# An own softmax maximum for each piece, and a new order of the turns and the value visits

## The edit

There are four parts. Each piece of 576 scores has its own maximum, and its exps and its sum use that one; ScalarE computes for each piece the factor exp(own maximum - maximum of the row), VectorE weighs the pieces' sums with it, and GpSimd multiplies each piece with its factor times the reciprocal. The copy of the first turned bank stands behind the exps of the step and no longer ahead of them. The third bank's turns (the ninth key block, and the keys or queries of the next pair) are made in row halves: the lower half in its old place, the upper one at the start of the next step. A unit's values are taken in three visits of three key blocks and no longer in four of 2, 2, 2 and 3, and the queries' turns stand at other steps. A `...` marks what is left out.

```diff
     LAG = 4
-    PV_AT = [1, 2, 3, 4]
-    VISITS = [(0, 2), (2, 4), (4, 6), (6, 9)]
+    VISITS = [[(0, 3), (3, 6), (6, 9)], [(0, 3), (3, 6), (6, 9)]]
     K_AT = [0, 2, 4]
-    Q_AT = [1, 3, 6]
+    Q_AT = [3, 5, 7]
     TB = KB - 1
...
     def visits(step):
         for u in range(UNITS):
-            if step - LAG - unit_end(u) in PV_AT:
-                return [(u, PV_AT.index(step - LAG - unit_end(u)))]
+            if 0 < step - LAG - unit_end(u) <= len(VISITS[u % 2]):
+                return [(u, step - LAG - unit_end(u) - 1)]
         return []
+
+    def visits_through(u):
+        return sum(len(VISITS[i % 2]) for i in range(u + 1))
     k_d = k.rearrange("b (g two) (p t) d -> (b g) two p t d", two=2, p=PART)
     v_d = v.rearrange("b (g two) (p t) d -> (b g) p two t d", two=2, p=PART)
...
             def normalize(r):
                 pool.wait_ge(recip_done, r + 1)
-                pool.tensor_tensor(probs[r % N_P][:], probs[r % N_P][:],
-                                   recip[:, r % 4:r % 4 + 1].to_broadcast([PART, S]), ALU.mult).then_inc(p_ready, 1)
+                pool.tensor_tensor(factor[:, r % 2], shrink[:, r % 4], recip[:, r % 4:r % 4 + 1].to_broadcast([PART, 2]),
+                                   ALU.mult).then_inc(factor_done, 1)
+                pool.wait_ge(factor_done, r + 1)
+                pieces = probs[r % N_P][:].rearrange("p (a j c) -> p a j c", a=2, j=2)
+                by = factor[:, r % 2].unsqueeze(1).unsqueeze(3).to_broadcast([PART, 2, 2, PW])
+                pool.tensor_tensor(pieces, pieces, by, ALU.mult).then_inc(p_ready, 1)
             sum_q(1)
             for r in range(N_TILES):
-                if r % 9 == 8 and r // 9 + 2 < PAIRS:
+                if r % 9 == 6 and r // 9 + 2 < PAIRS:
                     sum_q(r // 9 + 2)
                 normalize(r)
...
                         if t == TB - 1:
                             last.then_inc(turned[j], 1)
-            def turn_last(r):
-                pe.transpose(ring[2][:, 0:PART], probs[r % N_P][:, TB * PART:KB * PART], ident[:]).then_inc(turned[2], 1)
+            def third_bank(step, half):
+
+
+                kind, i = prep_of(step)
+                r = step - LAG
+                rows = slice(half * HALF, (half + 1) * HALF)
+                last = None
+                if not kind and not 0 <= r < N_TILES:
+                    return
+                if half == 0:
+                    wait_third_bank(step)
+                else:
+                    pe.wait_ge(upper_done, 1 + sum(prep_of(n)[0] is not None or 0 <= n - LAG < N_TILES
+                                                   for n in range(step)))
+                if kind:
+                    p, j = divmod(i, 3)
+                    src = k_raw if kind == "keys" else q_sum
+                    if j == 0 and half == 0:
+                        if kind == "keys":
+                            pe.wait_ge(k_loaded, 128 * (p + 1))
+                        else:
+                            pe.wait_ge(q_summed, p + 1)
+                    for n in range(3):
+                        c0 = (n + 1) * PART + half * HALF
+                        last = pe.transpose(ring[2][:, c0:c0 + HALF], src[rows, 3 * j + n].rearrange("p a d -> p (a d)"),
+                                            ident[rows, rows])
+                    if half == 1:
+                        last.then_inc(kp_full if kind == "keys" else qp_full, 1)
+                if 0 <= r < N_TILES:
+                    last = pe.transpose(ring[2][:, half * HALF:(half + 1) * HALF],
+                                        probs[r % N_P][rows, TB * PART:KB * PART], ident[rows, rows])
+                    if half == 1:
+                        last.then_inc(turned[2], 1)
+                if half == 0:
+                    last.then_inc(upper_done, 1)
             def values(u, j):
                 p, w = u // 2, width(u)
-                t0, t1 = VISITS[j]
+                t0, t1 = VISITS[u % 2][j]
                 for n in range(3):
                     if (t0 < TB) if n < 2 else (t1 > TB):
                         wait_kept(pe, unit_end(u), n)
...
                 turn_queries(i)
             for step in range(STEPS):
+                if step:
+                    third_bank(step - 1, 1)
                 if step < N_TILES:
                     scores(step)
                 if 0 <= step - LAG < N_TILES:
                     turn_halves(step - LAG)
-                kind, i = prep_of(step)
-                if kind:
-                    wait_third_bank(step)
-                    (turn_keys if kind == "keys" else turn_queries)(i)
-                if 0 <= step - LAG < N_TILES:
-                    if not kind:
-                        wait_third_bank(step)
-                    turn_last(step - LAG)
+                third_bank(step, 0)
                 for u, j in visits(step):
                     values(u, j)
                 if step in HIDDEN_AT:
...
                                scale=SCALE).then_inc(q_done, 1)
             def exps(r, j):
+                act.wait_ge(max_done, 2 * r + j + 1)
                 if j == 0:
-                    act.wait_ge(bias_ready, r + 1)
                     if r >= N_P:
                         act.wait_ge(turned[2], r - N_P + 1)
                     if r >= 4:
-                        act.wait_ge(sum_done, r - 3)
+                        act.wait_ge(weighed, r - 3)
                 act.activation(probs[r % N_P][:].rearrange("p (a c) -> p a c", a=2)[:, :, j * PW:(j + 1) * PW],
-                               scores_of(j), ACT.Exp, bias=bias[:, r % 2:r % 2 + 1],
-                               accum_out=row_sum[:, r % 4, j:j + 1]).then_inc(exp_done, 1)
+                               scores_of(j), ACT.Exp, bias=neg_max[:, r % 4, j:j + 1],
+                               accum_out=piece_sum[:, r % 4, j:j + 1]).then_inc(exp_done, 1)
+
+            def shrinks(r):
+
+                act.wait_ge(low_done, r + 1)
+                if r >= 4:
+                    act.wait_ge(p_ready, r - 3)
+                act.activation(shrink[:, r % 4], neg_max[:, r % 4], ACT.Exp, bias=low[:, r % 4:r % 4 + 1],
+                               scale=-1.0).then_inc(shrink_done, 1)
             def keep_turned(r, j):
                 act.wait_ge(turned[j], r + 1)
...
             def keep_x(u):
                 b, g = divmod(u // 2, HP)
-                act.wait_ge(pv_done, 2 * len(VISITS) * (u + 1))
+                act.wait_ge(pv_done, 2 * visits_through(u))
                 c0 = b * MAIN + u % 2 * 2 * PART
                 last = act.activation(xT[:, g, c0:c0 + 2 * PART], o_ps[:, 0:2 * PART], ACT.Copy)
                 if u % 2 == 1:
...
                 kind, i = prep_of(step - 1) if step else (None, 0)
                 if kind:
                     (keep_keys if kind == "keys" else keep_queries)(i)
+                if step < N_TILES:
+                    exps(step, 0)
+                    exps(step, 1)
                 if 0 <= step - LAG < N_TILES:
                     keep_turned(step - LAG, 0)
                 if step < N_TILES:
-                    exps(step, 0)
-                    exps(step, 1)
+                    shrinks(step)
                 for u, j in visits(step):
-                    if j == len(VISITS) - 1:
+                    if j == len(VISITS[u % 2]) - 1:
                         keep_x(u)
                 if step == N_TILES:
                     act.wait_ge(w_in_loaded, 16 * NG)
...
         def _(dve):
             def max_piece(r, j):
                 dve.wait_ge(s_full, 2 * (2 * r + j + 1))
-                dve.reduce_max(neg_max[:, r % 2, 2 * j:2 * j + 2], scores_of(j), axis=AX.X,
-                               negate=True).then_inc(max_done, 1)
+                if j == 0 and r >= 4:
+                    dve.wait_ge(shrink_done, r - 3)
+                dve.reduce_max(neg_max[:, r % 4, j:j + 1], scores_of(j), axis=AX.XY, negate=True).then_inc(max_done, 1)
             def max_tile(r):
                 dve.wait_ge(max_done, 2 * r + 2)
-                if r >= 2:
-                    dve.wait_ge(exp_done, 2 * (r - 1))
-                dve.tensor_reduce(bias[:, r % 2:r % 2 + 1], neg_max[:, r % 2, :], AX.X, ALU.min).then_inc(bias_ready, 1)
+                dve.tensor_reduce(low[:, r % 4:r % 4 + 1], neg_max[:, r % 4], AX.X, ALU.min).then_inc(low_done, 1)
             def sum_tile(r):
                 dve.wait_ge(exp_done, 2 * r + 2)
+                dve.wait_ge(shrink_done, r + 1)
+                dve.tensor_tensor(row_sum[:, r % 4, 0:2], piece_sum[:, r % 4], shrink[:, r % 4],
+                                  ALU.mult).then_inc(weighed, 1)
+                dve.wait_ge(weighed, r + 1)
                 dve.reduce_sum(sums[:, r % 4:r % 4 + 1], row_sum[:, r % 4, :], axis=AX.X).then_inc(sum_done, 1)
                 dve.wait_ge(sum_done, r + 1)
                 if r >= 4:
```

(21 more changed lines are left out.)

## The program it belongs to

```python
def _attn_ref(q, k, v):            # q, k, v: 4 x 8 x 1152 x 64
    q_pool = q.reshape(B, H, S // 2, 2, D).mean(axis=3)
    scores = scale * np.matmul(q_pool, k.transpose(0, 1, 3, 2))
    scores = scores - np.max(scores, axis=-1, keepdims=True)
    attn = np.exp(scores)
    attn = attn / (np.sum(attn, axis=-1, keepdims=True) + 1e-09)
    return np.matmul(attn, v)
def _moe_ref(x, w_in, w_out):      # x: 2304 x 512, w_in: 512 x 2048, w_out: 2048 x 512
    h = x @ w_in
    sp = np.where(h > 20.0, h, np.log1p(np.exp(np.minimum(h, 20.0))))
    return (h * np.tanh(sp)) @ w_out
```

## Baseline

| what | value |
|---|---|
| time of the profiled execution | 956.57 us |
| its span | 954.8 us |
| TensorE busy | 899.7 us (94%) |
| VectorE, ScalarE, GpSimd busy | 451.3, 451.3, 346.0 us |
| TensorE busy in 200 to 300 us | 95.39 us |
| VectorE, ScalarE, GpSimd busy there | 68.74, 73.07, 67.73 us |
| granted clock of TensorE there | 1.00 |
| GpSimd's product of a tile, L409 | 2107 ns |
| copy of the first bank on ScalarE, L617 (512 columns) | 0.60 us |
| copy of the third bank on ScalarE, L617 (128 columns) | 0.27 us |
| copy of keys or queries on ScalarE, L594, L599 | 0.50 us |
| visit of three blocks, odd unit, from its start to the next scores | 1.76 us (271.96 to 273.72) |

### One profiled run, no edit

How to read it: one execution, slowest core, us unless ns; L and a number is a source line. 1 busy time by engine, 2 the same in 40 slices (tenths; PEclk the granted TensorE clock), 3 DMA queues, 4 the chain that set the end, 5 groups by cost and what they waited for, 6 DMA issues and landing times.

```text
span 954.8 us, 17742 instructions
## 1 busy us (share of the span) xinstructions
PE 899.7 (94%) x6992; PEld 641.3 (67%) x6992; DVE 451.3 (47%) x960; ACT 451.3 (47%) x1085; POOL 346.0 (36%) x196
## 2 busy tenths in 40 slices
PE   4889999999999999999999789999999999999998
PEld 2556555655555555565555468888888888888897
DVE  2567666666766666676667534332112122111220
ACT  3577777777777777777776432221002101110110
POOL 1466676767675777577756300000000000000000
PEclk9999999999999999999999899999999999999999
DMA  5702311331133113311300050001000100100010
GB/s 140 234 5 73 76 50 28 76 76 50 28 76 75 47 30 76 75 39 38 77 21 7 1 176 1 1 1 45 1 0 1 45 1 1 45 0 1 1 45 23
DMA packets 92306, 42.56 MB, mean 45 GB/s; under 512 B 77632, under 2 KB 83776, under 8 KB 92224
## 3 DMA queue, kind: packets, MB, share of 16 engines
q1 hardware_dynamic: 92224, 41.43, 16.2%
HBM read 36.70 MB, written 4.72 MB: 43 GB/s over the span
## 4 chain that ended last, share of the span: by engine, by line
PE 82%; DVE 8%; issue 5%; ACT 2%; SPq 1%; DMA 1%; POOL 0%
PE s_ps L461 18%; PE o_ps L508 13%; PE s_ps L532 7%; PE s_ps L534 7%; PE s_ps L533 7%; DVE neg_max L698 7%; PE ring L488 5%; PE ring L555 5%; PE ring L554 5%; PE ring L553 5%; PE ring L434 2%; PE o_ps L554 2%; PE o_ps L553 2%; PE o_ps L555 2%; ACT probs L609 2%
## 5 line engine op out<-in xcount | busy, mean ns | idle before, releaser
L409 POOL TENSOR_TENSOR probs<-probs,recip 128x1152 f32<-128x1152 f32 x144 | 302.8, 2107 | 171.0 <-DVE recip L714 171.0
L698 DVE TENSOR_REDUCE neg_max<-s_ps 128x2 f32<-128x576 f32 x288 | 207.5, 754 | 161.4 <-PE s_ps L461 161.4
L461 PE MATMUL s_ps<-kT,qT 64*128 64x288 f32 (+1 forms) x1280 | 200.8, 451 | 29.9 <-ACT probs L609 27.3
L609 ACT ACTIVATE probs<-s_ps,bias 128x576 f32<-128x576 f32 x288 | 210.6, 736 | 15.6 <-DVE bias L705 10.8
L617 ACT ACTIVATE pT<-ring 128x512 f32<-128x512 f32 (+1 forms) x288 | 125.4, 437 | 147.8 <-PE ring L488 147.8
L461 PEld LDWEIGHTS s_ps<-kT,qT 64*128 64x128 f32 (+1 forms) x1280 | 92.3, 179 | 130.8 <-ACT probs L609 106.4
L508 PE MATMUL o_ps<-pT,v 128*64 128x320 f32 (+1 forms) x1152 | 167.3, 417 | 0.6 <-ACT pT L617 0.6
L647 ACT ACTIVATE t_sb<-s_ps 128x1024 f32<-128x1024 f32 x36 | 36.9, 1026 | 254.0 <-PE s_ps L534 253.8
L740 DVE CAST g_hi<-t_sb 128x1024 fp32r<-128x1024 f32 x36 | 25.0, 694 | 270.3 <-PE ring L555 262.2
L532 PE MATMUL s_ps<-x_hi,w_in_hi 128*128 128x512 f32 (+1 forms) x320 | 119.4, 373 | 8.3 <-DVE w_in_lo L723 5.3
L534 PE MATMUL s_ps<-x_hi,w_in_lo 128*128 128x512 f32 (+1 forms) x320 | 118.9, 372 | 0.0
(11 more groups left out here) (45 smaller groups left out, 754.4 us busy)
## 6 DMA issues: line engine op xcount, KB each, us to landing
v<-in_v_dram SPq DMA_DIRECT2D x32, 288.0 KB, 4.0
q_raw<-in_q_dram SPq DMA_DIRECT2D x16, 512.0 KB, 3.7
k_raw<-in_k_dram SPq DMA_DIRECT2D x64, 80.0 KB, 2.5
k_raw<-in_k_dram SPq DMA_DIRECT2D x64, 64.0 KB, 2.5
w_in_raw<-in_moe_w_in_dram SPq DMA_DIRECT2D x8, 512.0 KB, 8.1
w_out_raw<-in_moe_w_out_dram SPq DMA_DIRECT2D x8, 512.0 KB, 5.7
out_dram<-o_sb SPq DMA_DIRECT2D x16, 256.0 KB, 2.3
q_tail<-in_q_dram SPq DMA_DIRECT2D x32, 32.0 KB, 3.4
```

The source lines that it names most:

```text
L409: pool.tensor_tensor(probs[r % N_P][:], probs[r % N_P][:], recip[:, r % 4:r % 4 + 1].to_broadcast([PART, S]), ALU.mult).then_inc(p_ready, 1)
L461: last = pe.matmul(dst, qT[p % 2][rows, q_cols(g, n)], kT[p % 2][rows, k_cols(g, half, j)], start=True, stop=True)
L609: act.activation(probs[r % N_P][:].rearrange("p (a c) -> p a c", a=2)[:, :, j * PW:(j + 1) * PW], scores_of(j), ACT.Exp, bias=bias[:, r % ...
L698: dve.reduce_max(neg_max[:, r % 2, 2 * j:2 * j + 2], scores_of(j), axis=AX.X, negate=True).then_inc(max_done, 1)
```

## Expected

Light steps were taken as bound by the scores-maxima-exps loop, nearly by ScalarE, heavy ones priced by TensorE's work: 22.4 plus 8.3 to 9.3 us a pair against 31.98, 5 to 20 us less over sixteen pairs. Forecast 940 us, 926 to 955.

## Timing with the edit

Change in run time: -3.0%.

The kernel after takes 925.86 us (median of 4 runs, 923.09 to 929.35) against 954.25 us for the kernel before (median of 4 runs): a ratio of 0.9702 with a 95% interval of 0.9663 to 0.9742, 28 us less. That is faster, as forecast, but it lies just under the stated range.

The account below looks back on a forecast made before the run.

Parts of the forecast that it names:

- a shorter loop: Light attention step: first exp waits for one maximum only, so the loop loses about 0.75 + 0.2 us, to some 2.6 us.
- The first bank's copy behind the exps: ScalarE's order in a step: the first bank's copy, 0.6 us, leaves the place ahead of the exps.
- a preparation priced at 0.39 us: TensorE's turns of keys or queries for the next pair: 0.39 us counted as TensorE's own work.
- a little gain: Third bank's row halves: doubled instructions, upper ones in the wait before the scores or beside lower scores; gain given no figure.
- 22.4 us for the six: Six visited steps of a pair, on TensorE's work: 3.4, 3.8, 3.4, 4.1, 4.1 and 3.7 us, together 22.4.
- 8.3 to 9.3 us for the three light steps: Three steps of a pair without a visit: 2.6 to 3.1 us each, 8.3 to 9.3 together.
- the near bound: ScalarE in a light step: about 2.8 us a tile, 3.1 with a preparation copy, so it nearly bounds the step.
- Sixteen equal pairs: Attention stage: every pair goes from 31.98 to 30.7 to 31.7 us, a gain of 5 to 20 us in all.
- The second stage: The stage after attention, from about 530 us: claimed to be untouched by the change.
- a small product on VectorE: VectorE, each tile: listed as added work, with no time given.
- The way to the other side: Row halves cost TensorE 0.3 us more a step, copy behind exps delays turns: about 965 us; chance of slower 0.13.
- The visits of three blocks: TensorE's heavy steps: three key blocks a visit, 1.44 us for the even unit and 1.76 for the odd one.

## Afterwards

### Why the prediction was right in its mechanism and short in its size

The direction and the main mechanism were right. The prediction was 940 us, 926 to 955; the time is 925.86 us, under the range. A step is the work on one tile; a heavy step holds a visit (three key blocks of a unit multiplied with the values), a light one holds none. A pair of heads has six heavy steps and three light ones.

- **The main cause of the faster time is the own maximum for each piece.** It was forecast as a shorter loop: scores, one maximum, one exp and scores again. It holds: with one maximum of the row for both pieces put back, and all else kept, the kernel took 956.4 us, 1.0023 times the kernel before, and the light steps of a pair took 10.22 us and not 8.50.
- **The first bank's copy behind the exps** was named as a part of the same gain. It holds, and it is a condition of it: with the copy ahead again the kernel took 944.1 us, since ScalarE waited for turned data and copied them before the first exp. Without the own maximum it gains nothing: the kernel with one maximum for both pieces, at 956.4 us, had the copy behind the exps, too.
- **The step that failed first: a preparation priced at 0.39 us in the heavy steps.** The prediction added three turns of keys or queries in full to three of the six heavy steps, counted "a little gain" for the row halves without putting it into the sum, and came to 22.4 us for the six. They took 21.83 us in the pair shown (21.97 in the mean of thirteen). In two of the three steps with a preparation it cost 0.03 and 0.08 us (3.37 against 3.34 us, 3.74 against 3.66), as in the trace turns of one half of the rows run beside work of the other half. The third took 4.11 us, as counted. With the third bank turned whole again the same two steps took 3.70 and 4.02 us, 0.33 us more each than their neighbours without a preparation.
- **The term mis-sized beside it: 8.3 to 9.3 us for the three light steps.** They took 8.50 us, near the low end. Two slips stand in this term. The loop was to lose 0.95 of 3.36 us, which leaves 2.41 and not "some 2.6"; the shortest light step measured is 2.52. And three steps of 2.6 to 3.1 us make 7.8 to 9.3, not 8.3 to 9.3. Added rightly, the sum would have been 30.2 to 31.7 us a pair, a gain of up to 1.8 us a pair or 28 us: as much as came, though not by this sum alone, as said below. The high end came from ScalarE, with up to 3.1 us of work a step, as the near bound. ScalarE bound none of them: ahead of the exps it still waited 49.5 us for the maxima in 300 us of the trace. Where a light step took 2.86 us it was VectorE that had no pause; the prediction did not add up VectorE's work. With the whole third bank the light steps took 7.68 us (2.51 + 2.51 + 2.66), less than the lowest figure.
- **Sixteen equal pairs.** The prediction's sum was 30.7 to 31.7 us a pair, and the measured mean of thirteen pairs is 30.50 (31.99 before): 19.3 us for these thirteen, where 5 to 20 us were forecast for all sixteen. The first pair, which the sum took to be like the others, gave 9.4 us alone (37.93 to 28.54 us), the second lost 2.3 us to a wait for query rows that the new order asks for earlier, and the last eight steps gave 3.2. The second stage was held untouched, and it is: it took 2.3 us less in the two traces, which is within what it varies over the traces (412.5 to 415.7 us).
- **A cost that the prediction had as "a small product on VectorE" and priced at nothing.** It has a mean of 481 ns and takes up to 2017, because it waits for GpSimd's product, and it holds up the next maxima. Written with scalar products, which GpSimd does not hold up, the kernel took 916.7 us: the change as made loses 9 us to this wait, and most of what the row halves save. This error ran against the others: without it the time would have been further below the range. That the result lies only 0.14 us under the range is in part luck.
- **The way to the other side** was that row halves cost TensorE 0.3 us more a step, and that the copy behind the exps holds up the next turns. Neither happened. A heavy step without a preparation took 3.66 us with row halves and 3.69 with the whole third bank, and after a heavy step the scores go on to the next turns in 1.07 us as before (254.95 to 256.02).
- **The visits of three blocks** were taken as given in the sum. With four visits and the old steps for the queries' sums and turns the kernel took 922.8 us, not slower than the kernel after (ratios 0.9672 and 0.9702, intervals overlapping). The two together are not a cause of the gain; what each is worth alone stays open.

### What to carry to other kernels

When a loop over several engines sets the pace (here scores, maxima, exps, scores), cut it in pieces that need nothing from one another and correct the result later, off the loop; and then look at what stands in front of the shortened way in each engine's order, as the copy did here. Price a tiny instruction not by its size but by what it may have to wait for: a mean of 481 ns for two elements, where the shortest took 149, is a wait, and the instruction that ends with it tells for what. And do not multiply one pair by sixteen without a look at the first two: here they gave 7 of the attention's 30 us. When a part of a change seems to be worth nothing once undone, look for the wait that took its gain before calling it useless: row halves were worth 1.1 us, which is within the noise, with that wait and 13.5 us without it.

### What the runs showed of the hardware

A VectorE product of two tensors in SBUF does not end while GpSimd's product of tensors runs: 1.30 us for two elements, ending at 268.92 us with GpSimd's at 268.91, and 0.15 us where it started 0.04 us after GpSimd had ended (in the kernel with the third bank turned whole). 88 of 144 such products were held. Reductions, the reciprocal and the product with a scalar a partition took their usual time beside GpSimd: in the kernel with scalar products 85 of 144 sums, 48 of 144 reciprocals and 175 of 288 scalar products began while a GpSimd product or sum ran, and they took 155 to 158, 162 to 166 and 202 to 215 ns, as the others did. The Trainium skill, page "SBUF — State Buffer", section "SBUF: two separate sides", says that VectorE and GpSimd share a port pair, and that a VectorE instruction with two SBUF inputs and a GpSimd instruction that reads SBUF exclude one another for their whole length; the trace agrees, with 1.30 us for the held product.

TensorE turned 64-row pieces of one half of the rows beside work on the other half: in the kernel after a preparation's turn (L529) and one of the first two banks' turns (L500) start at the same 279.50 us. Three extra turns in row halves cost 0.03 and 0.08 us in two of the three heavy steps that have them, where three turns of 128 rows cost 0.33 us (4.02 against 3.69, third bank whole again) to 0.39 us (kernel before). In the third, behind a step without a visit, little of this shows: 4.11 us with row halves and 4.29 with the whole bank.
